# Chunked attention and two MLPs: first MLP's token groups of 2, 4, 4, 4, 4 tiles in place of 3, 3, 4, 4, 4

## What was changed

Group 0 of the first MLP gets 2 tiles and group 1 gets 4. Only tiles 0 and 1 have their attention before the first MLP. Tiles 2 to 5 have theirs inside group 0, with values after f = 5, 8, 11, 14 where three tiles stood at 6, 10, 14. The first `hidden` is 12 matmuls over 256 columns, where it was made in two parts behind a matmul that cleared the bank. The filler counts change, the buffers and semaphores of tile 2 go, tanh of group 1 uses one buffer like the later groups, and in group 0 the normalisation and block turning of a tile always come after the subtraction for tanh. The outputs of groups 0 and 1 are kept in the same buffer at other places.

```diff
-FIRST_TILES = 3
-TILES_IN = (3, 3, 4, 4, 4)
+FIRST_TILES = 2
+TILES_IN = (2, 4, 4, 4, 4)
+NEXT_TILES = 3
-BUSY = (5, 0, 2, 4, 2)
+BUSY = (5, 0, 4, 3, 2, 1)
 def block_at(g):
-    return {f: i for i, f in enumerate((6, 10, 14) if g == 0 else (2, 6, 10, 14))}
+    return {f: i for i, f in enumerate((5, 8, 11, 14) if g == 0 else (2, 6, 10, 14))}
-TILES_OF = ((0, 1, 2, 3, 4, 5), (6, 7, 10, 8, 9, 11), (12, 14, 15, 13, 16, 17))
+TILES_OF = ((0, 2, 3, 1, 4, 5), (6, 7, 10, 8, 9, 11), (12, 14, 15, 13, 16, 17))
-X_SPLIT = (0, 4, 9, 14, 19)
+X_SPLIT = (0, 5, 10, 15, 20)
...
         def act_words(n):
-            if n // FT >= 2:
+            if n // FT >= 1:
                 return pool_words[:, 4096:4608]
-            return y_stage[:, 1, 3, :] if n % 2 else pool_words[:, 4096:4096 + 3 * P]
+            return y_stage[:, 1, 3, 0:2 * P] if n % 2 else pool_words[:, 4096:4096 + 2 * P]
...
             def tanh(n):
-                    act.wait_ge(g_lo_done, n if n // FT >= 2 else n - 1)
+                    act.wait_ge(g_lo_done, n if n // FT >= 1 else n - 1)
...
             load_qk(0)
             load_qk(1, qk_loaded_1)
-            load_qk(2, qk_loaded_2)
             load_v(0)
             load_v(1, v_loaded_1)
-            load_v(2, v_loaded_2)
...
-                    early = scores_of is not None and scores_of > FIRST_TILES and f < FT - 1
+                    early = g > 0 and scores_of is not None and f < FT - 1
...
             shift(0)
             maximum(1)
             dve.wait_ge(eps_ready, 1)
             normalise(0)
             minus_maximum(1)
-            shift(2)
             normalise(1)
-            normalise(2)
             split_first_lo(0, 0)
             first_x_lo(0)
             first_x_lo(1)
-            first_x_lo(2)
...
                 if f == 0:
-                    for part in (slice(0, 2 * P), slice(2 * P, 3 * P)) if g == 0 else (here,):
-                        if g == 0:
-                            pe.wait_ge(first_x_hi_done, part.stop // P)
-                        for k in range(KT):
-                            ...
+                    if g == 0:
+                        pe.wait_ge(first_x_hi_done, FIRST_TILES)
+                    for k in range(KT):
+                        ...
...
             scores(1)
             keep_busy(BUSY[2])
-            wait_for_scores(2)
-            scores(2)
+            turn(0)
             keep_busy(BUSY[3])
-            turn(0)
-            keep_busy(BUSY[4])
             wait_for_values(0)
             values(0)
-            clear_first()
+            keep_busy(BUSY[4])
             turn(1)
-            turn(2)
             wait_for_values(1)
             values(1)
-            wait_for_values(2)
-            values(2)
+            keep_busy(BUSY[5])
             hidden(0, 0)
```

More of the change, by code:

```diff
@@ L214, in build @@
         eps = sb("eps", [P, 2, 4])
-        zero = sb("zero", [P, 1])
         row_inv = sb("row_inv", [P, 2, 4])
@@ L235, in build @@
         views_1 = qk_views(spare) + rest_views(spare[:, 2 * words:])
-        views_2 = qk_views(spare[:, 5 * words:]) + rest_views(pool_words[:, 0:3 * words])
         def views_of(t):
-            return {1: views_1, 2: views_2}.get(t, views)
+            return views_1 if t == 1 else views
         def weights_of(part, n, i, kt):
@@ L284, in kept_y @@
             both = bank[j].rearrange("p (t n) -> p t n", t=2)
-            if g < 2:
-                return [(y_stage[:, g, j, :], bank[j][:, 0:COLS[g]])]
+            if g == 0:
+                return [(y_stage[:, :, j, 0:P], bank[j][:, 0:COLS[0]].rearrange("p (t n) -> p t n", t=2))]
+            if g == 1:
+                return [(y_stage[:, :, j, P:HALF_TOKENS], both)]
             if g == 2:
@@ L309, in attention_banks @@
         def attention_banks(t):
-            first = 2 * t - 2 if t in (1, 2) else 6
+            first = 0 if t == 1 else 6
             return psum[:, first:first + 2, 0:256], psum[:, first:first + 2, 256:512]
@@ L314, in build @@
         qk_loaded_1, v_loaded_1 = sem("qk_loaded_1"), sem("v_loaded_1")
-        qk_loaded_2, v_loaded_2 = sem("qk_loaded_2"), sem("v_loaded_2")
         stage1_loaded = [sem(f"stage1_loaded{i}") for i in range(STAGE1)]
         ident_zero, ident_ready, eps_ready = sem("ident_zero"), sem("ident_ready"), sem("eps_ready")
-        zero_ready = sem("zero_ready")
         w_hi_done, w_lo_done = sem("w_hi_done"), sem("w_lo_done")
@@ L550, in _ @@
                 sp.wait_ge(values_ready, t)
-                if t in FIRST_OF[3:]:
+                if t in FIRST_OF[2:]:
                     sp.wait_ge(x_lo_done, X_SPLIT[FIRST_OF.index(t) - 1])
@@ L647, in keep_x @@
                     act.wait_ge(x_lo_done, X_SPLIT[splits])
-                to = x_last if i == FIRST_TILES else x_next[:, :, i * P:(i + 1) * P]
+                to = x_last if i == NEXT_TILES else x_next[:, :, i * P:(i + 1) * P]
                 act.activation(to.rearrange("p k (c s) -> p c k s", c=2),
@@ L654, in split_x_hi @@
                 act.wait_ge(h_ready, FT * g)
-                if TILES_IN[g] > FIRST_TILES:
+                if TILES_IN[g] > NEXT_TILES:
                     act.activation(x_hi[:, :, 3 * P:4 * P], x_last, ACT.Copy).then_inc(x_hi_done, 1)
@@ L733, in _ @@
             exps(1)
-            exps(2)
             copy_turned(0)
@@ L738, in _ @@
             copy_turned(1)
-            copy_turned(2)
             keep_first_x_hi(1)
-            keep_first_x_hi(2)
             split_first_hi(1, 0)
@@ L875, in maximum @@
                 scores = attention_banks(t)[0].rearrange("p m (i k) -> p m i k", i=4)
-                if 1 < t < FIRST_TILES:
-                    dve.wait_ge(shifted, t - 1)
                 dve.tensor_reduce(out=(row_max_1 if t == 1 else row_max)[:, :, :], in_=scores, op=ALU.max, axis=AX.X).then_inc(max_done, 1)
@@ L1001, in _ @@
             dve.memset(eps[:, :, :], 1e-9).then_inc(eps_ready, 1)
-            dve.memset(zero[:, :], 0.0).then_inc(zero_ready, 1)
             shift(0)
@@ L1154, in wait_for_scores @@
             def wait_for_scores(t):
-                if t in (1, 2):
-                    pe.wait_ge(qk_loaded_1 if t == 1 else qk_loaded_2, 32)
+                if t == 1:
+                    pe.wait_ge(qk_loaded_1, 32)
                 else:
-                    pe.wait_ge(qk_loaded, 32 if t == 0 else 32 * (t - 1))
+                    pe.wait_ge(qk_loaded, 32 if t == 0 else 32 * t)
                 if t == FIRST_TILES:
@@ L1190, in wait_for_values @@
                     pe.wait_ge(blocks_ordered, 128 * (t - FIRST_TILES + 1))
-                if t in (1, 2):
-                    pe.wait_ge(v_loaded_1 if t == 1 else v_loaded_2, 16)
+                if t == 1:
+                    pe.wait_ge(v_loaded_1, 16)
                 else:
-                    pe.wait_ge(v_loaded, 16 if t == 0 else 16 * (t - 1))
+                    pe.wait_ge(v_loaded, 16 if t == 0 else 16 * t)
             def values(t):
@@ L1229, in hidden @@
                 if f == 0:
-                    for part in (slice(0, 2 * P), slice(2 * P, 3 * P)) if g == 0 else (here,):
-                        if g == 0:
-                            pe.wait_ge(first_x_hi_done, part.stop // P)
-                        for k in range(KT):
[L1234 to L1237, removed]
+                    if g == 0:
+                        pe.wait_ge(first_x_hi_done, FIRST_TILES)
+                    for k in range(KT):
+                        if g > 0:
+                            pe.wait_ge(x_hi_done, X_SPLIT[g] - KT + k + 1)
+                        pe.matmul(ps, w_hi[:, 0, cols(k)], x_hi[:, k, here], start=k == 0, stop=False)
+                        pe.matmul(ps, w_lo[:, 0, cols(k)], x_hi[:, k, here], start=False, stop=False)
                     if g == 0:
@@ L1242, in hidden @@
                             pe.wait_ge(x_lo_done, X_SPLIT[g] - KT + k + 1)
-                        mm = pe.matmul(ps, w_hi[:, 0, cols(k)], x_lo[:, k, here], start=False, stop=k == KT - 1, skip_group_check=g == 0)
+                        mm = pe.matmul(ps, w_hi[:, 0, cols(k)], x_lo[:, k, here], start=False, stop=k == KT - 1)
                     mm.then_inc(h_ready, 1)
@@ L1294, in keep_busy @@
                     pe.matmul(bank[4][:, 0:P], ident[:, :], ident[:, :], start=True, stop=True)
[L1296 to L1300, removed]
             pe.wait_ge(ident_ready, 1)
```

## The program it belongs to

```python
# q, k, v: (4, 8, 576, 64); 2304 tokens, d_model 512, d_ff 2048
q_c, k_c, v_c = (a.reshape(B, H, 9, 64, D) for a in (q, k, v))
scores = (1 / sqrt(64)) * q_c @ k_c.transpose(0, 1, 2, 4, 3)
attn = exp(scores - scores.max(-1)); attn = attn / (attn.sum(-1) + 1e-9)
x = (attn @ v_c) as (2304, 512)
h = x @ w_in;  g = h - tanh(h);  x = g @ w_out          # first MLP
h = x @ w_in2; g = h * tanh(softplus(h)); out = g @ w_out2   # second MLP
```

## Baseline

| | |
|---|---|
| time, median of 3 | 786.79 us |
| the profiled execution | 787.02 us, span 785.2 us |
| TensorE busy | 778.9 us (99%) |
| TensorE weight loads | 724.8 us (92%) |
| VectorE busy | 484.0 us (62%) |
| ScalarE busy | 374.9 us (48%) |
| GpSimd busy | 209.9 us (27%) |
| granted TensorE clock | 1.00 of full speed |
| chain that ended last | TensorE 98%, VectorE 1%, DMA 1% |

### One profiled run, no edit

One profiled execution on the slowest core, in us unless ns is written; L12 is line 12 of the kernel. 1 busy time (PEld: TensorE's weight loads), 2 busy tenths in 40 slices (PEclk: granted clock), 3 DMA queues, 4 the chain that ended last, 5 costly groups with the idle time before them and its releaser, 6 DMA issues.

```text
span 785.2 us, 13128 instructions
## 1 busy us (share of the span) xinstructions
PE 778.9 (99%) x5136; PEld 724.8 (92%) x5136; DVE 484.0 (62%) x690; ACT 374.9 (48%) x607; POOL 209.9 (27%) x271
## 2 busy tenths in 40 slices
PE   8999999999999999999999999999999999999998
PEld 7999999988888888888888999999999999999998
DVE  6876655564455554445552697886466886465874
ACT  4544434433333333333332687544577544567533
POOL 2420244403323143303440354202342202341000
PEclk9999999999999999999999999999999999999999
DMA  8653266532543343312463746997424896423683
GB/s 268 207 183 97 94 200 200 192 112 104 174 162 114 111 165 121 110 52 81 142 220 121 265 160 210 331 410 267 153 79 146 301 409 254 139 82 108 217 276 124
DMA packets 50956, 140.58 MB, mean 179 GB/s; under 512 B 7504, under 2 KB 15440, under 8 KB 50896
## 3 DMA queue, kind: packets, MB, share of 16 engines
q1 hardware_dynamic: 39648, 96.75, 35.8%
q0 software_dynamic: 11104, 42.74, 15.7%
q10 hardware_dynamic: 144, 0.26, 0.1%
HBM read 99.88 MB, written 35.91 MB: 173 GB/s over the span
## 4 chain that ended last, share of the span: by engine, by line
PE 98%; DVE 1%; DMA 1%; ACT 0%; issue 0%; DVEq 0%
PE psum L1260 8%; PE psum L1262 8%; PE psum L1261 8%; PE psum L1247 8%; PE psum L1249 8%; PE psum L1248 8%; PE psum L1362 7%; PE psum L1400 7%; PE psum L1401 7%; PE psum L1363 7%; PE psum L1364 7%; PE psum L1402 7%; PE psum L1203 1%; PE psum L1169 1%; PE psum L1236 1%; PE psum L1237 1%
## 5 line engine op out<-in xcount | busy, mean ns | idle before, releaser
L940 DVE TENSOR_TENSOR pool_words<-psum,pool_words 128x512 f32<-128x512 f32 (+1 forms) x80 | 50.5, 632 | 111.3 <-ACT pool_words L666 111.3
L1260 PE MATMUL psum<-g_hi,w_hi 128*128 128x512 f32 (+1 forms) x320 | 117.6, 367 | 0.0
L1262 PE MATMUL psum<-g_hi,w_lo 128*128 128x512 f32 (+1 forms) x320 | 117.5, 367 | 0.0
L1261 PE MATMUL psum<-g_lo,w_hi 128*128 128x512 f32 (+1 forms) x320 | 117.5, 367 | 0.0
L1247 PE MATMUL psum<-x_hi,w_hi 128*128 128x512 f32 (+1 forms) x300 | 111.9, 373 | 0.0
L1249 PE MATMUL psum<-x_hi,w_lo 128*128 128x512 f32 (+1 forms) x300 | 110.3, 368 | 0.0
L1248 PE MATMUL psum<-x_lo,w_hi 128*128 128x512 f32 (+1 forms) x300 | 110.2, 367 | 0.0
L666 ACT ACTIVATE pool_words<-psum 128x512 f32<-128x512 f32 (+1 forms) x80 | 44.2, 553 | 134.3 <-PE psum L1249 124.4
L1362 PE MATMUL psum<-w_hi 128*128 128x384 f32 x288 | 96.4, 335 | 0.0
L1363 PE MATMUL psum<-w_lo,w_hi 128*128 128x384 f32 x288 | 96.2, 334 | 0.0
L1364 PE MATMUL psum<-w_hi,w_lo 128*128 128x384 f32 x288 | 96.2, 334 | 0.0
(11 more groups left out here) (155 smaller groups left out, 1571.1 us busy)
## 6 DMA issues: line engine op xcount, KB each, us to landing
w_hi<-s_hi SPq DMA_DIRECT2D x42, 512.0 KB, 5.9
w_lo<-s_lo SPq DMA_DIRECT2D x42, 512.0 KB, 7.5
w_hi<-t_hi SPq DMA_DIRECT2D x18, 384.0 KB, 6.3
w_lo<-t_lo SPq DMA_DIRECT2D x18, 384.0 KB, 7.5
w_hi_words<-w SPq DMA_DIRECT2D x11, 512.0 KB, 3.5
w_lo_words<-w SPq DMA_DIRECT2D x11, 512.0 KB, 3.6
pool_words<-qT SPq DMA_DIRECT2D x18, 256.0 KB, 4.2
pool_words<-v SPq DMA_DIRECT2D x18, 256.0 KB, 3.9
```

The source lines that it names most:

```text
L1260: pe.matmul(ps, w_hi[:, 1, cols], g_hi[:, s, here], start=f == 0, stop=False)
L1261: pe.matmul(ps, w_hi[:, 1, cols], g_lo[:, s, here], start=False, stop=False)
L1262: mm = pe.matmul(ps, w_lo[:, 1, cols], g_hi[:, s, here], start=False, stop=f == FT - 1)
```

## A guess before measuring

TensorE, busy 99% of the span, bounds the kernel, with VectorE stalling it in group 0. Sum: 786.8 - 0.5 + 3.9 + 3.5 = 793.7, taken as 792.5 us for partial catch-up; range 788.3 to 797.

## Timing with the edit

New time over old: 1.051, so slower.

The changed kernel takes 827.2 us (825.56 to 828.08, 6 runs) against 786.83 us before (786.44 to 787.25, 6 runs): the ratio is 1.051 (95% interval 1.0499 to 1.0521), 40.4 us slower. The prediction said slower and 792.5 us.

The account below looks back on a forecast made before the run.

Parts of the forecast that it names:

- Direction: Whole kernel: slower, at 792.5 us from 786.8; chances faster 0.13, within 0.2% 0.15, slower 0.72.
- The step that failed: Later tiles in group 0: VectorE delays weight chunks, 1.1 to 1.5 us three times; block reordering may add, unpriced.
- The first group's chain: Start of group 0: VectorE's chain, shortened to 14.7 us, gives third g_lo near 30.4 us; TensorE stalls 3.9 us.
- The later weight chunks: Later tiles in group 0: TensorE waits for weight chunks' low parts, 1.1 to 1.5 us three times, about 3.5 us.
- The start: Before the first MLP: one tile less and no zero matmul, so first product at 15.7 us instead of 16.8.
- The gain of 0.5 us: Without stalls: shorter start, less tile 2's scores and values (about 1.2 us) returning inside group 0, gains some 0.5 us.
- The other side: Whole kernel: VectorE's waits close up with 256 columns, no stall stays, only shorter start counts, 785.0 us; faster 0.13.

## Looking back

### Why the prediction was right or wrong

The main cause of the 40.4 us is the reordering of the transposed blocks for the attention tiles inside group 0: eight DMAs of SBUF to SBUF, issued one after the other by SyncE in 5.0 us, of which the last lands 2.6 to 4.5 us later. With these DMAs alone left out the changed kernel took 797.0 us in place of 827.2. Of these 30.2 us some 1.6 stand ahead of the first product in the profiled executions (17.61 against 16.02 us), long before the first of these DMAs is issued; about 28.6 are the DMAs and the slow clock behind their waits. Of the 10 us that are left, 5.4 are VectorE's chain.

- *Direction.* The forecast said slower (chance 0.72), since VectorE's work would not fit into the shorter f. Slower was right, and VectorE is the smaller cause: with its transposition and multiplication taken away as well, the time fell from 797.0 to 791.6 us.
- *The step that failed.* The forecast put each later tile at 1.1 to 1.5 us, by VectorE's work up to the next weight chunk, and of the reordering it said only that it "may add to it", with no price. The rows for a price were in the trace of before: SyncE starts the eight DMAs at 49.36 us and issues them until 54.3. From the scores' end to the transposition's end it is about 6 us after the change, then 7.0 to 8.9 us for the reordering, 13 to 15 us in all for tiles 3 to 5; TensorE has 7.6 us of work before it needs the blocks (in the kernel without the reordering, from 36.19 to 45.10 us less a wait of 1.36), with three f (blocks of d_ff) of 2.85 us between tiles. Four waits of 4.2 to 6.1 us, 20.8 us in all, are the term that was missing.
- *That the distance is enough, without the narrow group,* was shown on the kernel before: with its three tiles at f = 6, 8, 10 in place of 6, 10, 14, and nothing else changed, it took 802.5 us and waited 5.59 and 5.39 us for the same DMAs. No run moved the tiles of the changed kernel further apart.
- *That the issue is a large part of it:* with four of the eight DMAs issued by ScalarE's queue, the changed kernel took 808.4 us and waited 7.2 us for the reordering in place of 20.8.
- *The clock.* The forecast had no term for it. Behind waits of 4.2 to 6.1 us the granted clock is 0.50 of full speed for 5 us, in the last case for 2.6 us (0.71 over 5 us); the busy time of TensorE is 10.9 us longer. The Trainium skill, page "TensorE: Matmul & The Clock Gate", part 1, says that this clock has two states, 1.2 and 2.4 GHz, and that it falls to the lower one when the engine idles; the trace agrees (0.50 behind each of the first three waits). No run takes the clock's share alone away. An estimate from two traces is 7.8 us: from the y1 product behind a wait to the end of the next scores TensorE needs 18.3 us in four stretches, and 10.5 without the reordering. These stretches lie ahead of the next tile's chain, so they count in full; what was slow behind the scores ran while that chain was under way. With a filler of 2.62 us in each wait, which kept the clock up behind two of the four, the changed kernel took 822.9 us, 4.3 us less, of which 1.5 us lie ahead of the first product in the profiled executions.
- *The first group's chain.* The forecast had the low part of the third g (g_lo, from VectorE) near 30.4 us and 3.9 us of stall. Measured in the kernel without the reordering: the y1 product that waits for it starts at 30.57 us, and the waits up to there are 1.7 and 1.1 us for VectorE and 0.4 for g. The mechanism was right, and the size was 0.7 us too high.
- *The later weight chunks.* Forecast at 1.1 to 1.5 us three times; with the reordering left out, 4.1 us in three waits of 1.36 us. Right.
- *The start.* Forecast: first product at 15.7 us in place of 16.8, and no loss anywhere near it. Measured at 16.02 us with the reordering left out, and at 17.61 in the profile of the changed kernel. New waits of 1.4 us for GpSimd's scaling and 0.4 us for the high part of x stand in it; that TensorE's work for the third tile had covered them before is a reading that no run tests. The gain of 0.5 us does not follow from the two terms given for it, 1.1 us of start less 1.2 us for the third tile's scores and values; the rest is the undivided first product, from which it is 3.03 us to the first scores of group 0 where before it was 4.80, 0.5 us more than the narrower matmuls explain.
- *The other side.* That only the shorter start would count, at 785.0 us, was excluded by every run that kept the new groups: the least, with reordering and part of VectorE's work left out, was 791.6 us.

So the 40.4 us are 30.2 from the kernel without the reordering (827.2 less 797.0; some 28.6 for the reordering with its clock and 1.6 for the start, by the profiled executions), 5.4 for VectorE's chain in the attention tiles (797.0 less 791.6), and the 4.8 us that are left above 786.8, which no run takes apart; the trace of the kernel with VectorE's work taken away has waits of 1.7 us for GpSimd's scaling and 1.7 us for a weight chunk among them. Without the reordering the forecast of 792.5 us is 4.5 us from the measured 797.0.

### What to carry to other kernels

When work with a fixed latency (here scores, softmax, transposition, and a chain of small DMAs, 13 to 15 us) is hidden behind matmuls, price its whole length against the matmul time between its start and its consumer, and do so for every engine and queue in it; a queue that no wait names today is the one to look up before the matmul time shrinks. Eight DMAs from one queue cost the sum of their issues, so shortening that sum, or a second queue, comes before finer scheduling. When a wait on TensorE grows, add a term for the clock behind it: here, as estimated, some 2.1 us behind each of three waits and 1.3 us behind the fourth. Before a difference of one or two us is put down to an edit, compare the traces up to the first place where the edit acts: here up to 1.6 us of a gain stood ahead of it.

### What the runs showed of the hardware

A DMA of 32 KB from SBUF to SBUF occupied the issuing queue for about 0.6 us, and eight of them for 4.95 us, in the kernels before and after alike. Landing took 1.8 us in the median, but 2.6 to 4.5 us for the last of eight in group 0, and the longer ones fell together with other transfers: the last DMA of a tile took 2.63 us with 147 GB/s on all queues meanwhile, and 3.79, 4.17 and 4.52 us with 254 to 267 GB/s. No run took these transfers away, so that they are the reason is not shown. The Trainium skill, page "DMA: Bandwidth & Descriptors", section "Issuing engines are not separate DMA queues", says that issuing from several engines saves only the time of initiation, "which is usually small relative to the DMA itself". Here it was not small: eight issues took 4.95 us where one such DMA lands in 1.8, and half of them on a second queue took 18.8 us from the kernel.

The clock followed the idle time of TensorE, but not by the length of one wait alone. Behind 2.24 and 1.58 us with filler ahead of them it stayed at 1.00. With the queues split, it fell behind 2.73 us, where TensorE had also waited 1.94 us for weights and worked for 1.7 us between the two waits; it stayed at 1.00 behind 2.64 us, with 1.09 us for weights and the same work between. In the first of these it fell to 0.50 when the product was already running for 0.8 us; with filler, behind 4.17 us, it stood at 1.00 when work resumed and fell 0.6 us later, while behind 3.80 us it stood at 0.50 at once. Behind waits of 4.2 us and more it stood at 0.50 when work resumed.

The small matmuls at the start ran at two speeds in kernels with the same instructions up to there: those of the first values took 1.13 us at 13.09 us in the changed kernel, and 0.69 us at 12.05 us in the one without the reordering, with a granted clock of 1.00 in the records of both. The first product started 1.6 us apart, at 17.61 and 16.02 us, which these slower matmuls bring about for the most part. With filler in the waits it started at 16.09 us, and with the queues split at 16.95. What decides it stayed open.
